# Attention in chunks of 64 rows, with all its products as 64x64 blocks

### Which function is being tuned?

```python
def _attn_ref(q, k, v):                       # q, k, v: (4, 8, 576, 64) float32
    scores = np.matmul(q, k.transpose(0, 1, 3, 2)) / np.sqrt(64)
    gamma = 1.0 - 2.0 ** (-5.0 - np.arange(8))
    rel = pos[:, None] - pos[None, :]         # pos = np.arange(576)
    Dmat = np.where(rel >= 0, gamma[:, None, None] ** rel[None], 0.0)
    return np.matmul(scores * Dmat[None], v)

def reference(...):
    x = _attn_ref(q, k, v) as (2304, 512)
    x = _moe_ref(x, ...)                      # 8 experts 512 -> 1024 -> 512, all tokens through all, balanced weights
    return _moe2_ref(x, ...)                  # 8 experts, each token through its best one
```

### What does the change do?

Chunks have 64 rows: 9 a batch, 36 in all. One load brings q (head dimension on the partitions) and k and v (rows there) as 128 partitions of 3 KB. The rows of k and v lie on 64 partitions a half, heads spread over the two halves. Every k is transposed by eight products with an identity block; scores, state, cross and output are eight 64x64x64 products each, ordered over the four quarters of the array. The state of one chunk and the transposed k of a later one lie in one pair of banks and are copied to SBUF by one ScalarE instruction; VectorE adds the state to the sum in SBUF. There is one pair of score banks and one of output banks. One mask and one output copy a chunk cover both banks of a pair. Gate work, splits and the work around the first expert step are moved to chunk numbers that stand for about the same rows.

```diff
 F = 1024
-C = 96
+C = 64
...
@@ -365,9 +368,12 @@
         block = ctx.enter_context(nc.Block())
 
 
-        SC = ((2, 3), (6, 7))
-        OB = (0, 4)
-        STB = 5
+        SCP, OBP, SKP = pair[1], pair[2], pair[3]
+        SC, OB, SKB = (2, 3), (4, 5), (6, 7)
+
+        def both(two, n=4):
+
+            return two[:, :].rearrange("p (b x) -> p b x", b=2)[:, :, 0:n * C].rearrange("p b (a i) -> p b a i", a=n)
 
         BA, BB, BC = 0, 2, 3
         L2B = (4, 5, 7)
...
@@ -399,8 +405,7 @@
         @block.sync
         def _(sp):
             def load_chunk(b, c):
-                sp.dma_start(QK[c][:, :, :, :], qk[b, c]).then_inc(s_qk[c], 16)
-                sp.dma_start(KV[c][:, :, :, :], kv[b, c]).then_inc(s_kv[c], 16)
+                sp.dma_start(QKV[c][:, :, :, :], qkv[b, c]).then_inc(s_qkv[c], 16)
 
             def reload_chunk(b, c):
...
@@ -438,18 +443,10 @@
                     sp.dma_start(sorted_rows[bass.ds(((e - 1) * FILL + i) * P, P), :], blank[:, :]).then_inc(s_blank, 16)
 
             sp.dma_start(atab[:, :], attn_tab).then_inc(s_atab, 16)
-            for c in range(2):
-                sp.dma_start(QK[c][:, :, :, :], qk[0, c]).then_inc(s_qk[c], 16)
-            sp.dma_start(KV[0][:, :, :, :], kv[0, 0]).then_inc(s_kv[0], 16)
+            load_chunk(0, 0)
             sp.dma_start(ktab[:, 0:P], keep_tab[:, 0:P]).then_inc(s_id, 16)
-            for c in range(2, NC):
-                sp.dma_start(QK[c][:, 0, :, :], qk[0, c][:, 0, :, :]).then_inc(s_qk[c], 16)
-                sp.dma_start(KV[c][:, 0, :, :], kv[0, c][:, 0, :, :]).then_inc(s_kn[c], 16)
-                if c == 2:
-                    sp.dma_start(KV[1][:, :, :, :], kv[0, 1]).then_inc(s_kv[1], 16)
-                else:
-                    sp.dma_start(KV[c - 1][:, 1, :, :], kv[0, c - 1][:, 1, :, :]).then_inc(s_kv[c - 1], 16)
-            sp.dma_start(KV[NC - 1][:, 1, :, :], kv[0, NC - 1][:, 1, :, :]).then_inc(s_kv[NC - 1], 16)
+            for c in range(1, NC):
+                load_chunk(0, c)
             sp.dma_start(wgraw[:, :, :], wg1.rearrange("(a p) e -> p a e", p=P)).then_inc(s_wg1, 16)
             with sp.Fori(1, B - 1) as b:
...
@@ -729,27 +726,26 @@
 
         @block.scalar
         def _(act):
-            def keys(c):
-                act.wait_ge(s_kT, c - 1)
-                nc.scalar.activation(QK[c][:, 1, :, :], bank[RB][:, 0:G * C].rearrange("p (g i) -> p g i", g=G),
-                                     ACT.Copy).then_inc(s_kTc, 1)
+            def keys(n):
+                act.wait_ge(s_kT, n + 1)
+                nc.scalar.activation(SK[n % 2][:, :, 2:4, :], both(SKP)[:, :, 2:4, :], ACT.Copy).then_inc(s_sk, 1)
 
             def chunk(b, c):
                 n = b * NC + c
                 if c < NC - 1:
                     act.wait_ge(s_stp, b * (NC - 1) + c + 1)
-                    for h in range(2):
-                        rows, cols = slice(DH * h, DH * h + DH), slice(DH * h, DH * h + DH)
-                        nc.scalar.activation(ST[(c + 1) % 2][rows, :, cols],
-                                             bank[STB][rows, 0:G * DH].rearrange("p (g d) -> p g d", g=G),
-                                             ACT.Copy).then_inc(s_st, 1)
-                if n + 2 < NC:
-                    keys(n + 2)
+                if n + 2 < B * NC:
+                    act.wait_ge(s_kT, n + 3)
+                if n > 1:
+                    act.wait_ge(s_st, (n - 1) // NC * (NC - 1) + (n - 1) % NC)
+                parts = slice(0 if c < NC - 1 else 2, 4 if n + 2 < B * NC else 2)
+                if parts.start < parts.stop:
+                    nc.scalar.activation(SK[n % 2][:, :, parts, :], both(SKP)[:, :, parts, :],
+                                         ACT.Copy).then_inc(s_sk, 1)
                 act.wait_ge(s_o, n + 1)
                 at = (b // 2 * NC + c) * C
-                nc.scalar.activation(Xf[at // W][:, :, b % 2, at % W:at % W + C],
-                                     bank[OB[c % 2]][:, 0:G * C].rearrange("p (g i) -> p g i", g=G),
-                                     ACT.Copy).then_inc(s_x, 1)
+                nc.scalar.activation(Xf[at // W][:, :, b % 2, at % W:at % W + C].rearrange("p (a b) i -> p b a i", b=2),
+                                     both(OBP, 2), ACT.Copy).then_inc(s_x, 1)
 
             def w1_hi(k, s, i):
...
@@ -976,13 +974,23 @@
                                         cdecay[:, c, :].unsqueeze(2).to_broadcast([P, G, C]),
                                         ALU.mult).then_inc(s_qd, 1)
 
-            def mask(n, c):
-                for odd in range(2):
-                    dve.wait_ge(s_sc, n * 2 + odd + 1)
-                    nc.vector.tensor_tensor(PT[c % 2][:, odd, :, :],
-                                            bank[SC[c % 2][odd]][0:C, 0:G * C].rearrange("p (g i) -> p g i", g=G),
-                                            causal.unsqueeze(1).to_broadcast([C, G, C]),
-                                            ALU.mult).then_inc(s_pt, 1)
+            def mask(n):
+                dve.wait_ge(s_sc, n + 1)
+                nc.vector.tensor_tensor(PT[n % 2][:, :, :, :], both(SCP, 2),
+                                        causal.unsqueeze(1).unsqueeze(1).to_broadcast([P, 2, 2, C]),
+                                        ALU.mult).then_inc(s_pt, 1)
+
+            def state(n):
+
+                c = n % NC
+                dve.wait_ge(s_sk, n + 3)
+                if c == 0:
+                    ins = nc.vector.tensor_copy(ST[1][:, :, :, :], SK[n % 2][:, :, 0:2, :])
+                else:
+                    dve.wait_ge(s_st, n // NC * (NC - 1) + c)
+                    ins = nc.vector.tensor_tensor(ST[(c + 1) % 2][:, :, :, :], ST[c % 2][:, :, :, :],
+                                                  SK[n % 2][:, :, 0:2, :], ALU.add)
+                ins.then_inc(s_st, 1)
 
             def x_term(sb, i):
...
@@ -1033,11 +1041,13 @@
                 nc.vector.tensor_tensor(W1L[k][:, 6:14, :], sums[:, :, :, :].rearrange("p i a f -> p (i a) f"),
                                         W1H[k][:, 6:14, :].bitcast(F32), ALU.subtract).then_inc(s_w1l, 1)
 
-            mask(0, 0)
+            mask(0)
             for n in range(B * NC):
+                if n % NC < NC - 1:
+                    state(n)
                 if n < B * NC - 1:
-                    mask(n + 1, (n + 1) % NC)
-                if n == 3:
+                    mask(n + 1)
+                if n == 4:
                     dve.wait_ge(s_wgz, 1)
...
@@ -1465,69 +1475,79 @@
         def _(pe):
             mm = nc.tensor.matmul
 
-            def keys(c):
-
-                pe.wait_ge(s_kn[c], 16)
-                if c == 2:
+            quads = [(a, b, o) for a in range(2) for b, o in ((0, 0), (1, 1), (0, 1), (1, 0))]
+
+            quads = [(a, b, o) for a in range(2) for b, o in ((0, 0), (1, 1), (0, 1), (1, 0))]
+
+            def keys(n):
+
+                pe.wait_ge(s_qkv[n % NC], 16 * (n // NC + 1))
+                if n == 0:
                     pe.wait_ge(s_id, 16)
-                else:
-                    pe.wait_ge(s_kTc, c - 2)
-                for g in range(G):
-                    last = nc.tensor.transpose(bank[RB][:, g * C:(g + 1) * C],
-                                               KV[c][:, 0, 2 * g:2 * g + 2, :].rearrange("i h d -> i (h d)"),
-                                               ident[0:C, 0:C])
+                if n > 0:
+                    pe.wait_ge(s_sk, n)
+                for a, b, o in quads:
+                    rows, heads = slice(C * b, C * b + C), slice(DH * o, DH * o + DH)
+                    last = mm(bank[SKB[b]][heads, (2 + a) * C:(3 + a) * C], QKV[n % NC][rows, 1, 2 * a + o, :],
+                              ident[rows, rows], start=True, stop=True, skip_group_check=True)
                 last.then_inc(s_kT, 1)
 
-            def scores(n, c):
+            def scores(n):
 
                 pe.wait_ge(s_qT, n + 1)
-                if 1 < n < NC:
-                    pe.wait_ge(s_kTc, n - 1)
-                for h in range(H):
-                    rows = slice(DH * (h % 2), DH * (h % 2) + DH)
-                    last = mm(bank[SC[c % 2][h % 2]][0:C, (h // 2) * C:(h // 2 + 1) * C], QK[c][rows, 1, h // 2, :],
-                              QT[c % 3][rows, h // 2, :], start=True, stop=True)
-                    if h >= H - 2:
-                        last.then_inc(s_sc, 1)
+                pe.wait_ge(s_sk, n + 1)
+                if n > 0:
+                    pe.wait_ge(s_pt, n)
+                for a, b, o in quads:
+                    heads = slice(DH * o, DH * o + DH)
+                    last = mm(bank[SC[o]][C * b:C * b + C, a * C:(a + 1) * C], SK[n % 2][heads, b, 2 + a, :],
+                              QT[n % 3][heads, 2 * a + b, :], start=True, stop=True, skip_group_check=True)
+                last.then_inc(s_sc, 1)
 
             def chunk(b, c, more):
                 n = b * NC + c
+                if c < NC - 1:
```

(155 more changed lines are left out.)

4 lines of the change are left out of this document (2 added, 2 removed).

### What did one profiled run look like?

One profiled execution on the slowest core, in us unless ns is written; L12 is line 12 of the kernel. 1 busy time (PEld: TensorE's weight loads), 2 busy tenths in 40 slices (PEclk: granted clock), 3 DMA queues, 4 the chain that ended last, 5 costly groups with the idle time before them and its releaser, 6 DMA issues. The chain is left out here.

```text
span 1894.3 us, 30597 instructions
## 1 busy us (share of the span) xinstructions
PE 1873.1 (99%) x10814; PEld 1680.8 (89%) x10814; DVE 1205.8 (64%) x2201; ACT 650.2 (34%) x1135; POOL 1089.1 (57%) x910
## 2 busy tenths in 40 slices
PE   8999999999999999999999999999999999999997
PEld 7789989999999999999999999999999999888997
DVE  3886665555667777776556677877656565533533
ACT  3443343333334333333333433333333333323221
POOL 5866666666678657666667876766766663111111
PEclk8999999999999999999999999999999999999999
DMA  8724444454444222222212122221233222412752
GB/s 231 202 67 151 157 159 152 150 170 160 152 157 145 67 67 84 67 84 67 66 66 67 67 78 67 85 75 59 90 101 106 96 69 106 151 37 84 258 174 67
DMA packets 124548, 211.37 MB, mean 112 GB/s; under 512 B 9054, under 2 KB 58974, under 8 KB 124448
## 3 DMA queue, kind: packets, MB, share of 16 engines
q1 hardware_dynamic: 119408, 194.52, 31.5%
q0 software_dynamic: 5040, 15.51, 2.4%
HBM read 161.86 MB, written 49.19 MB: 111 GB/s over the span
## 5 line engine op out<-in xcount | busy, mean ns | idle before, releaser
L1262 DVE SCALAR_TENSOR_TENSOR acc<-bank,Pw,acc 128x512 f32<-128x512 f32 x516 | 386.0, 751 | 233.7 <-PE bank L1582 222.1
L1582 PE MATMUL bank<-W2H,HL 128*128 128x512 f32 x1152 | 450.1, 391 | 0.0
L1581 PE MATMUL bank<-W2L,HH 128*128 128x512 f32 x1152 | 450.0, 391 | 0.0
L1580 PE MATMUL bank<-W2H,HH 128*128 128x512 f32 x1152 | 449.3, 390 | 0.5 <-DVE acc L1256 0.5
L595 POOL TENSOR_TENSOR W1L<-w1raw,W1H 128x512 fp32r<-128x512 f32 (+1 forms) x190 | 191.7, 1031 | 327.1 <-ACT W1H L763 327.1
L1557 PE MATMUL bank<-XHa,W1H 128*128 128x384 f32 x960 | 321.2, 335 | 0.4 <-DVE c L1235 0.2
L1561 PE MATMUL bank<-XHa,W1L 128*128 128x384 f32 x960 | 320.8, 334 | 0.0
L1559 PE MATMUL bank<-XLa,W1H 128*128 128x384 f32 x960 | 320.7, 334 | 0.0
L786 ACT ACTIVATE HH<-c 128x384 fp32r<-128x384 f32 x288 | 150.6, 526 | 488.6 <-PE bank L1582 324.2
L1582 PEld LDWEIGHTS bank<-W2H,HL 128*128 128x128 f32 x1152 | 216.2, 188 | 45.3
L1580 PEld LDWEIGHTS bank<-W2H,HH 128*128 128x128 f32 x1152 | 216.4, 188 | 43.1 <-DVE acc L1256 0.7
(11 more groups left out here) (212 smaller groups left out, 2892.1 us busy)
## 6 DMA issues: line engine op xcount, KB each, us to landing
w1raw<-in_moe_w SPq DMA_DIRECT2D x96, 512.0 KB, 4.3
w2raw<-in_moe_w SPq DMA_DIRECT2D x96, 512.0 KB, 3.4
sorted_rows<-blank SPq DMA_DIRECT2D x147, 257.0 KB, 3.6
Wa<-in_moe_w SPq DMA_DIRECT2D x7, 2048.0 KB, 8.2
Wb<-in_moe_w SPq DMA_DIRECT2D x7, 2048.0 KB, 9.7
QK<-qk SPq DMA_DIRECT2D x20, 384.0 KB, 5.0
KV<-kv SPq DMA_DIRECT2D x20, 384.0 KB, 6.6
nxt<-sorted_rows POOLq DMA_DIRECT2D x23, 257.0 KB, 3.0
```

Source lines behind the costliest of these rows:

```text
L1262: ins = nc.vector.scalar_tensor_tensor(tile, psum, weight, tile, ALU.mult, ALU.add)
L1580: mm(dst, HH[:, h, tok], W2H[s][:, m, :], start=(m == 0), stop=False)
L1581: mm(dst, HH[:, h, tok], W2L[s][:, m, :], start=False, stop=False)
L1582: last = mm(dst, HL[:, h, tok], W2H[s][:, m, :], start=False, stop=(m == 1))
```

### What were the times without the change?

| what | value |
|---|---|
| median of three runs | 1895.86 us |
| span of the profiled execution | 1894.3 us |
| TensorE busy over the span | 99% |
| first score product, first product of the expert layer | 6.43 us, 92.83 us |
| granted clock at 20-25, 25-30, 30-35 us | 0.71, 0.50, 0.77 |
| DMA share at 10-15, 15-20, 20-25 us | 1.07, 1.09, 1.04 |
| VectorE busy at 55-60, 60-65, 65-70 us (of 5) | 4.77, 5.00, 4.87 us |
| loads of a chunk, QK and KV | 384 KB each |
| GpSimd, scaled q and scaled v of a chunk, mean | 1.10 us, 1.22 us |
| VectorE, the work on one gate product (68.14 to 71.7 us) | four of 0.56 us and four transposes in 1.19 us |
| VectorE, one difference for the splits, at 61.08 us | 1.83 us |

### What was expected?

The prediction took TensorE (no gaps from 40 to 70 us) and VectorE (full from 55 us) to bound the attention stage. Packing -2, loads -3, start +2, VectorE +3, stalls +3 summed to +3 us: 1899 us, range 1883 to 1912.

### Did it help?

Run time went up by 0.74%.

The changed kernel takes 1909.45 us (1907.62 to 1912.06) against 1896.12 us: a ratio of 1.0074, 95% interval 1.0057 to 1.0090. It is slower by 13.3 us, or 0.7%.

A forecast was written before the change was run, and what follows sets the result against it.

The forecast's parts named there:

- A group of eight blocks takes 0.42 us, 172 of them 72 us: Attention products on TensorE: 172 groups four abreast at an estimated 0.42 us, 72 us against 74 us before.
- the slope of the two-abreast groups: Attention groups before: 0.62 us for 64 columns, 0.81 us for 96, so about 0.4 of the 0.62 us are columns.
- The gain of packing is eaten by the fifth group and the greater number of chunks: Attention on TensorE: key transposes and one and a half times as many chunks leave 72 us against 74 us.
- Gate work and splits stall TensorE by some 3 us more: Attention: without double score and output banks, VectorE's gate work (3.4 us) and splits (1.8 us) stall TensorE, some 3 us.
- The start gets longer by a key copy, 1 to 2 us: Start of the attention stage: a key copy is added, making it 1 to 2 us longer.
- VectorE takes about 0.8 us a chunk: Attention: mask and state sum per 64 rows, against 1.09 us for two masks per 96; adds about 3 to 4 us.
- GpSimd stays hidden: Attention: GpSimd's two products shrink from 2.3 us to about 1.4 us a chunk and stay hidden.
- The loads of q, k and v cost less, some 3 us: Attention loads: 384 KB a chunk instead of 768 KB, so early waits at a saturated DMA shrink, perhaps 3 us.
- The other side: Attention: groups at 0.35 us save 12 us, a denser start's clock 5 us, giving 1882 us; chance of faster 0.31.

### Why was the prediction right on the direction and wrong on the mechanism?

The forecast was 1899 us, 3 us slower; measured were 1909.45 us, 13.3 us slower, inside the given range and far from its centre. The likeliest direction was right. The sum behind it was not, and that the time fell into the range is luck: the packing gained more than the sum had, and idle time that the sum did not have took it back and 11.9 us more.

**The main cause.** The attention stage got 11.9 us longer (104.73 against 92.83 us to the first expert product). TensorE was busy in it for 7.3 us less (71.6 in place of 78.9 us) and idle for 18.8 us more (26.3 in place of 7.5 us), through two limits that the sum had as nothing or as small.

First, and for 13.9 of the 18.8 us, the instructions of TensorE. 36 chunks of 160 instructions in place of 24 of about 128 need 22 loads of 16 KB instead of 12, and the changed kernel gets one in about 4.1 us where it runs free. TensorE stood still under "issue", the profile's name for idle time without a releaser, for 15.7 us, against 1.8 us before: 14.1 us among the products of the attention, 124 or 248 matmul records apart, and 1.6 us in front of the first expert product. With the same columns made in half of the instructions (and wrong values) these gaps fell to 0.2 us and the stage was 7.5 us shorter. With 24 instructions a chunk fewer for the keys the whole kernel took 1902.87 us, and the gaps inside the stage fell from 14.1 to 7.5 us. With 32 more a chunk it took 1932.05 us, of which only 9.0 us are more such gaps; the split products are slower by themselves, and the clock was lower.

Second, VectorE in front of a chain that had lost its second banks. TensorE's waits for masks and state sums rose from 1.4 us to 5.9 us, and with the same columns in half of the instructions to 12.6 us; the stage of that run was still 4.4 us longer than before the change. With the gate sums taken off VectorE too (11.2 us of its work) these waits fell to 4.2 us and the stage ended at 82.34 us, while the same cut in the kernel before moved the end by 0.1 us, to 92.69 us. But only 5.3 of the 14.9 us gained are idle time, and 8.3 us are busy time of the same products at a mean granted clock of 0.98 in place of 0.86. How much of that step is VectorE itself stays open. That the lost second banks are what lets VectorE's work through to TensorE is argued from the waits and not shown: double banks were not tried. The part of the output and cross chain alone stays open too; a chunk without gap or VectorE wait took 1.8 us for 64 rows.

Point by point:

- "A group of eight blocks takes 0.42 us, 172 of them 72 us": mis-sized, it measured 0.25 us, 172 x 0.25 = 43 us. The array packed better than the slope of the two-abreast groups said. Only 7.3 us show as less busy time of TensorE in the stage. Part of the rest is that the cross term waits for the output copy: it starts 0.47 us after the keys in place of 0.25 us.
- "The gain of packing is eaten by the fifth group and the greater number of chunks": this is where the step failed. Work was not what grew; the number of instructions was, which had no term at all, and it measured 13.9 us. A stop of this kind stood in the profile before, 1.79 us under "issue" in the middle of an output group at 21.64 us. It told that such stops exist, but not at what pace: the chunks of 3.09 us from 40 us on, with one load in about 6 us, had none.
- "Gate work and splits stall TensorE by some 3 us more": right in kind, too small in size. The named waits on VectorE rose from 1.4 to 5.9 us while the loads held TensorE back, and to 12.6 us when they did not.
- "The start gets longer by a key copy, 1 to 2 us": right, 1.9 us of waiting for the first key copy.
- "VectorE takes about 0.8 us a chunk": 0.418 + 0.482 = 0.90 us, near enough. "GpSimd stays hidden": right, 0.9 us of waits on it in the stage, where the kernel before had 2.9 us.
- "The loads of q, k and v cost less, some 3 us": right in sign. The share of the DMA was 0.46 at 65 to 70 us for 1.04. A third of the rows (768) was through TensorE at 40.06 us, against 41.90 us before, although the first score product came 3.2 us later (9.64 us for 6.43 us). How much of that is the loads stays open, as the kernel before had its one stop there and a clock of 0.50 from 25 to 30 us. The changed kernel loses its time in the other two thirds.
- The other side ("0.35 us a group and the clock up, 1882 us") had the right premise on the groups, which were faster still, and the wrong end: a faster group only reaches the next load of instructions sooner. The clock was no better either, 0.95 in the mean of the stage against 0.94 before, and 0.66 from 105 to 110 us, right after the stage, where the kernel before had 1.00 and 1.0 us more was lost.

The Trainium skill ("TensorEngine Tiling (Array Packing)", section "PSUM Bottleneck") warns that tiling speeds up TensorE but not the copies out of PSUM. The trace agrees: groups of 0.25 us stand beside an output copy of 0.38 us and a copy of state and keys of 0.60 us a chunk.

### What carries over to other kernels?

Before cutting products into smaller blocks, count the instructions and not only the columns: an fp32 block is four of them (two weight loads and two matmuls). Groups of 0.25 us would use a load of 256 up in about 2 us, and with the waits for the output copy they did in 2.9 us (39.34 to 42.21 us), where one came in 4.1 us. The kernel before took about 6 us for one and had a single stop. Transposes in place of identity products gave the same keys with fewer instructions and won back half of the loss. Blocks twice as wide closed the gaps, but here they use the weights of one head for two, so they are a probe and no remedy; they are one where neighbouring columns share their weights. And where a second bank is given up, look for the longest piece of other work on the engine that must clear the one bank: TensorE waited for it here.

### What did the runs show of the hardware?

- A stop under "issue" inside a group, 124 or 248 matmul records after the last, is a load of instructions that came late. It came with the DMA idle too (3 GB/s from 85 to 95 us). Where nothing else held TensorE, one load took 3.7 to 4.8 us from gap to gap. A wait of TensorE for another engine can take the place of such a stop: none stood at the block that began at 35.54 us, right after a wait of 1.95 us for a mask.
- Four 64x64 blocks abreast run a group of eight fp32 products of 64 columns in 0.25 us, against 0.62 us for eight 96x64 products two abreast. The same columns as four products of 128 took 0.22 to 0.24 us (41.25, 41.49 and 41.71 us in the run with the wide products), hardly less, with half of the instructions.
- Splitting 64 columns into two of 32 took a group of 96x64 products from 0.62 us to 1.08 us, 39 ns for a record of 64 columns and 34 ns for one of 32: between these two the product hardly costs by its columns. In blocks of 64x64 the same split took a group from 0.25 us to 0.70 us.
- The granted clock was 0.51 to 0.67 from 40 to 80 us when TensorE did only half of the columns a chunk, and 0.86 in the mean of the stage in the run with the wide products, where it waited 12.6 us for VectorE. With these waits cut to 4.2 us it was 0.98.
